# Attention kernel: two heads share one block-diagonal product back to rows, and small operations are spread over other steps

## The diff under test

The sum of high and low rows moves from the product to GpSimd. ScalarE stores a group as two copies of 64x384 (`HALF`) in place of one of 128x384 (`OS`), GpSimd adds them into one half of the rows of `OP` (`half_sum`), and when two heads have filled both halves, one product with a block-diagonal `EB` (144 columns) brings both back to rows. So L413 runs once a head in place of twice; so do the normalising product and the sums. The cluster dots of part 3 and the first two one-hot operations move into the last step of the head before. The store of the first group moves from step 4 to step 5. The last group of the last head stays single (`EBL`), and the one of the head before it gets a product of its own (`back_alone`).

```diff
@@ TensorE
-            def back(g, grp):
-                pe.wait_ge(os_done, HG * g + grp + 1)
+            def back(w, grp):
+                pe.wait_ge(sum_done, 2 * HG * w + HG + grp + 1)
+                pe.wait_ge(os_done, 4 * (HG * (w + 1) + grp))
                 for t in range(GT):
-                    last = nc.tensor.matmul(obank[:, t * HW:(t + 1) * HW], OS[:, t * P:(t + 1) * P],
-                                            EB[:, bass.ds(g % H, 1), :].rearrange("p a w -> p (a w)"), start=True, stop=True)
+                    last = nc.tensor.matmul(obank[:, 2 * t * HW:2 * (t + 1) * HW], OP[:, grp, t * P:(t + 1) * P],
+                                            EB[:, bass.ds(2 * (w % (H // 2)), 2), :].rearrange("p a w -> p (a w)"), start=True, stop=True)
                 last.then_inc(back_done, 1)
+            def back_first_half():
+                pe.wait_ge(sum_done, HG * PAIRED + 1)
+                pe.wait_ge(xo_done, HEADS - 1)
...
                         if i == 0:
                             if not before:
                                 prep_part(h + 1, 1 - par, 2)
-                            if not far:
                                 prep_part(h + 1, 1 - par, 3)
-                            if before:
+                            else:
                                 values(h - 1, 1 - par, 1, 0)
...
-                            if before:
-                                back(h - 1, 1)
+                            if not start:
+                                back(w - 1, par)
...
-                        else:
-                            back(h, 0)
-                            if not end:
-                                prep_part(h + 2, par, 2)
+                            if far:
+                                back_alone()
+                        elif not end:
+                            prep_part(h + 2, par, 2)
+                            prep_part(h + 2, par, 3)
...
             last_values(0, 0, GT - 1)
+            back_first_half()
             last_values(1, GT - 1, GT)
@@ ScalarE
             def store(g, grp):
                 act.wait_ge(pv_done, HG * g + grp + 1)
-                nc.scalar.activation(OS[:, :], obank[:, 0:GT * P], ACT.Copy).then_inc(os_done, 1)
+                if needed(HG * g + grp - 1):
+                    act.wait_ge(sum_done, HG * g + grp - 1)
+                for n in range(2):
+                    nc.scalar.activation(HALF[grp][:, n, :], obank[n * D:(n + 1) * D, 0:GT * P], ACT.Copy).then_inc(os_done, 1)
...
-                        if i == 4:
+                        if i == 5:
                             store(h, 0)
@@ GpSimd
+            def half_sum(g, grp):
+                y = HG * g + grp
+                pool.wait_ge(os_done, 2 * y + 2)
...
+                at = (g % 2) * D
+                nc.gpsimd.tensor_tensor(OP[at:at + D, grp, :], HALF[grp][:, 0, :], HALF[grp][:, 1, :], ALU.add).then_inc(sum_done, 1)
...
                 if g > 1:
-                    operands(g)
+                    highs(g)
+                    half_sum(g - 2, 0)
+                    lows(g)
...
                 mask_rows(g)
+                if g > 1:
+                    half_sum(g - 2, 1)
@@ VectorE
                         if i < 2 and before and not far:
-                            for m in ((0, 1, 2), (3, 4))[i]:
+                            for m in ((2,), (3, 4))[i]:
                                 one_hots(h + 1, m)
...
-                        if before and i == 1:
-                            inverse_sums(h - 1, 1 - par, 1)
-                        if before and i == 2:
-                            normalise(h - 1, 1)
-                        if i == 4:
-                            inverse_sums(h, par, 0)
+                        if i == 2 and not start:
+                            normalise(w - 1, par)
+                        if i == 5 and not end:
+                            one_hots(h + 2, 0)
+                            one_hots(h + 2, 1)
+                        if par and i == 3:
+                            inverse_sums(w, 0)
+                        if par and i == 5:
+                            inverse_sums(w, 1)
...
-            normalise(HEADS - 1, 0)
-            dve.wait_ge(xo_done, GROUPS - 1)
-            inverse_sums(HEADS - 1, 1, 1)
+            normalise_alone()
+            normalise(HP - 1, 0, 1, PS[:, 3, :])
...
+            dve.wait_ge(xo_done, HEADS)
+            follows(nc.vector.tensor_tensor(LG[:, JT:NT, :], LG[:, JT:NT, :], XO[:, JT:NT, of_head(H - 2)], ALU.add))
```

More of the change, by code:

```diff
@@ L4 @@
 from contextlib import ExitStack
-F32, F32R, BF16, I32 = mybir.dt.float32, mybir.dt.float32r, mybir.dt.bfloat16, mybir.dt.int32
+F32, F32R, BF16, I32, U16 = mybir.dt.float32, mybir.dt.float32r, mybir.dt.bfloat16, mybir.dt.int32, mybir.dt.uint16
 ALU = mybir.AluOpType
@@ L31 @@
 GROUPS = HEADS * HG
+MASKS = 3
+PAIRED = HEADS - 1
 OPS = 6
@@ L38 @@
 SQUARES = 2 * JT
-ONEHOTS, SHIFTED = 23, 38
+ONEHOTS, SHIFTED = 25, 40
 WHY = "counts and offsets of a partition of the tokens"
@@ L91, in program @@
         tok_now = sb("tok_now", [P, 2], I32)
-        table = sb("table", [1, 3, E], I32)
+        table = sb("table", [1, 3, E, 2], U16)
         ready_n = EQ[0:1, 3, 0:1].bitcast(I32)
@@ L118, in program @@
         EB = esb("EB", [P, H, HW])
-        zeros = esb("zeros", [P, 2 * XW])
+        EBL = esb("EBL", [P, HW])
         QK = [esb(f"QK{i}", [P, JT, 2, D]) for i in range(2)]
@@ L128, in program @@
         PTH = [esb(f"PTH{i}", [P, JT, GT * P], F32R) for i in range(2)]
-        PTL = [esb(f"PTL{i}", [P, JT, GT * P], F32R) for i in range(2)]
+        with nc.sbuf_tensor("ebuf", [E, DM], F32) as ebuf, nc.sbuf_tensor("edup", [E, H, 2, D], F32) as edup:
+            pass
+        PTL = [esb(f"PTL{i}", [P, JT, GT * P], F32R) for i in (1, 0)][::-1]
         OS = esb("OS", [P, GT * P])
+        with nc.sbuf_tensor("zeros", [P, 2 * XW], F32) as zeros:
+            pass
+        HALF = [esb(f"HALF{i}", [D, 2, GT * P]) for i in range(HG)]
+        OP = esb("OP", [P, HG, GT * P])
         NM = esb("NM", [P, 2, JT])
         SM = esb("SM", [P, 2, JT, 2])
-        RS = esb("RS", [P, GT])
+        RS = esb("RS", [P, HG, GT, 2])
         AMX, AM2 = esb("AMX", [P, 2 * JT]), esb("AM2", [P, 2 * JT])
@@ L182, in program @@
         os_done, rs_done, xo_done, last_part = sem("os_done"), sem("rs_done"), sem("xo_done"), sem("last_part")
+        sum_done = sem("sum_done")
         raw_in = [[sem(f"raw_in{n}_{i}") for i in range(4)] for n in range(2)]
@@ L207, in program @@
         prep, obank = PS[:, 6, :], PS[:, 7, :]
+        oh_ps = PS[:, 6, :].bitcast(BF16)[:, 0:S]
         cbank = pt_bank[0][:, 0:P]
-        oh_ps = PS[:, 6, :].bitcast(BF16)[:, 0:S]
         half = [slice(0, 3 * P), slice(3 * P, S)]
@@ L272, in _ @@
             load_expert(0, 0)
+            sp.wait_ge(pool_ready, 8)
+            sp.dma_start(xs_dram[TOK:TOK + CH, :].rearrange("(r p) w -> p r w", p=P),
+                         zeros[:, :].rearrange("p (r w) -> p r w", r=2)).then_inc(zero_rows, 16)
             with sp.Fori(1, HP) as pr:
@@ L383, in scores @@
                 if i < 2:
-                    pe.wait_ge(oh_done, 3 * g + 2 + i)
+                    pe.wait_ge(oh_done, MASKS * g + 2 + i)
                 o = s_bank(i % 2)
@@ L391, in scores, with values @@
                 last.then_inc(s_done, 1)
-            def values(g, par, grp, part):
+            def values(g, par, grp, part, backs=0):
                 y = HG * g + grp
@@ L399, in values @@
                     if needed(y):
-                        pe.wait_ge(xo_done, y)
+                        pe.wait_ge(os_done, 2 * y)
+                    if needed(backs):
+                        pe.wait_ge(xo_done, backs)
                 for kt in range(3 * part, 3 * part + 3):
@@ L407, in values, with back_alone, steps @@
                     last.then_inc(pv_done, 1)
-            def back(g, grp):
-                pe.wait_ge(os_done, HG * g + grp + 1)
+            def back(w, grp):
+                pe.wait_ge(sum_done, 2 * HG * w + HG + grp + 1)
+                pe.wait_ge(os_done, 4 * (HG * (w + 1) + grp))
                 for t in range(GT):
-                    last = nc.tensor.matmul(obank[:, t * HW:(t + 1) * HW], OS[:, t * P:(t + 1) * P],
-                                            EB[:, bass.ds(g % H, 1), :].rearrange("p a w -> p (a w)"), start=True, stop=True)
+                    last = nc.tensor.matmul(obank[:, 2 * t * HW:2 * (t + 1) * HW], OP[:, grp, t * P:(t + 1) * P],
+                                            EB[:, bass.ds(2 * (w % (H // 2)), 2), :].rearrange("p a w -> p (a w)"), start=True, stop=True)
                 last.then_inc(back_done, 1)
-            def steps(h0, start=False, end=False):
+            def back_alone():
+                pe.wait_ge(sum_done, HG * PAIRED)
+                for t in range(GT):
```

(137 more changed lines are left out.)

20 lines of the change are left out of this document (7 added, 13 removed).

## What the kernel has to compute

```python
# 1. attention, B=2, H=8, S=768, D=64, 16 clusters; a query sees only keys of its own cluster
q_assign = argmax(q_n @ c_n.T); k_assign = argmax(k_n @ c_n.T)      # per head
mask = q_assign[:, :, :, None] == k_assign[:, :, None, :]
scores = where(mask, (q @ k.T) / sqrt(D), -1e9)
attn = exp(scores - max(scores)); attn /= attn.sum(-1) + 1e-9
x = (attn @ v) with the heads side by side                          # 1536 x 512
# 2. mixture of 8 experts, one expert a token (argmax of xn @ en.T / tau): relu(x @ w1[e]) @ w2[e], times the gate
# 3. x @ w_in (512 x 2048), a rational function of it, @ w_out
```

## Where the time went without the edit

| what | value |
|---|---|
| measured time | 774.72 us (774.29 to 776.34) |
| span of the profiled execution | 772.8 us |
| PE busy, whole span | 752.0 us (97%) |
| 78 to 111 us (about two heads) | PE 33.00, PEld 31.26, DVE 28.58, ACT 26.43, POOL 23.48 us busy of 33.00; granted clock 1.00 |
| 280 to 300 us (end of attention, router) | PE 15.24, DVE 16.76, ACT 10.25, POOL 8.76 us busy of 20.00; granted clock 0.77 |

### One profiled run, no edit

The page is one execution under the profiler, slowest core; times in us unless marked ns, Lnnn a source line. Parts: engine busy times, 40 slices in busy tenths (PEclk is TensorE's granted clock), DMA queues, the critical chain, the costliest instruction groups (busy, mean ns, idle before and its releaser), DMA issues.

```text
span 772.8 us, 15710 instructions
## 1 busy us (share of the span) xinstructions
PE 752.0 (97%) x5382; PEld 697.2 (90%) x5386; DVE 602.7 (78%) x1011; ACT 462.5 (60%) x887; POOL 374.2 (48%) x346
## 2 busy tenths in 40 slices
PE   8899999999999988999999999999999999999996
PEld 4799999999999866999999999989899999999995
DVE  5788888888888988675676765799977777778774
ACT  5778887788777871222212222468776767667672
POOL 3867767776566207654243542947232323223232
PEclk9999999999999997999999999999999999999999
DMA  9411112111140058367544676600000000000000
GB/s 260 115 32 32 41 32 49 31 31 41 31 153 1 1 201 308 100 228 247 203 160 158 223 248 207 229 1 1 1 28 1 28 1 27 1 0 27 0 27 27
DMA packets 70147, 68.27 MB, mean 88 GB/s; under 512 B 31704, under 2 KB 55128, under 8 KB 70112
## 3 DMA queue, kind: packets, MB, share of 16 engines
q1 hardware_dynamic: 67104, 60.31, 24.7%
q0 software_dynamic: 2080, 7.29, 2.5%
q10 hardware_dynamic: 928, 0.23, 0.1%
HBM read 56.99 MB, written 10.83 MB: 88 GB/s over the span
## 4 chain that ended last, share of the span: by engine, by line
PE 55%; issue 23%; POOL 9%; DVE 7%; ACT 3%; DMA 2%; POOLq 0%; SPq 0%; ACTq 0%; DVEq 0%
PE PS L430 8%; PE PS L563 8%; PE PS L565 7%; PE PS L564 7%; POOL HL L1012 6%; PE PS L404 4%; PE PS L405 4%; PE PS L389 4%; PE PS L390 4%; PE PS L371 3%; PE PS L413 2%; POOL xs_dram L984 2%; POOL out L1021 1%; PE PS L363 1%; PE PS L559 1%
## 5 line engine op out<-in xcount | busy, mean ns | idle before, releaser
L563 PE MATMUL PS<-XH,w_high 128*128 128x256 f32 x640 | 182.5, 285 | 1.5 <-DVE XL L1305 1.4
L565 PE MATMUL PS<-XH,w_low 128*128 128x256 f32 x640 | 182.3, 285 | 0.0
L564 PE MATMUL PS<-XL,w_high 128*128 128x256 f32 x640 | 182.3, 285 | 0.0
L913 POOL TENSOR_SCALAR w_high<-w_raw 128x1024 fp32r<-128x1024 f32 x80 | 105.1, 1335 | 94.6 <-DMA w_raw<-in_moe_w 80.3
L1012 POOL TENSOR_TENSOR HL<-U,HH 128x512 fp32r<-128x512 f32 x48 | 63.0, 1312 | 174.5 <-ACT HH L849 174.5
L563 PEld LDWEIGHTS PS<-XH,w_high 128*128 128x128 f32 x640 | 124.0, 194 | 4.7 <-DVE w_low L1135 2.3
L564 PEld LDWEIGHTS PS<-XL,w_high 128*128 128x128 f32 x640 | 124.0, 194 | 1.7
L565 PEld LDWEIGHTS PS<-XH,w_low 128*128 128x128 f32 x640 | 123.9, 194 | 0.0
L1151 DVE TENSOR_TENSOR PTL<-PS,PTH 128x384 fp32r<-128x384 f32 x192 | 98.0, 552 | 32.0 <-ACT PTH L734 31.6
L1135 DVE TENSOR_TENSOR w_low<-w_raw,w_high 128x1024 fp32r<-128x1024 f32 x77 | 110.5, 1462 | 1.3 <-issue 1.1
L734 ACT ACTIVATE PTH<-PS 128x384 fp32r<-128x384 f32 x192 | 83.6, 489 | 42.6 <-PE PS L430 41.9
(11 more groups left out here) (211 smaller groups left out, 1672.7 us busy)
## 6 DMA issues: line engine op xcount, KB each, us to landing
w_raw<-in_moe_w SPq DMA_DIRECT2D x64, 512.0 KB, 7.5
xs<-xs_dram SPq DMA_DIRECT2D x8, 578.0 KB, 3.8
w_raw<-in_moe_w_in SPq DMA_DIRECT2D x8, 512.0 KB, 7.7
w_raw<-in_moe_w_out SPq DMA_DIRECT2D x8, 512.0 KB, 6.1
QK<-in_q SPq DMA_DIRECT2D x16, 192.0 KB, 3.1
V<-in_v SPq DMA_DIRECT2D x16, 192.0 KB, 2.4
QK<-in_k SPq DMA_DIRECT2D x15, 192.0 KB, 3.3
x_dram<-XO SPq DMA_DIRECT2D x1, 1728.0 KB, 7.2
```

The lines of the kernel that those rows point to most:

```text
L563: nc.tensor.matmul(o, wh, xh, start=first, stop=False)
L564: nc.tensor.matmul(o, wh, xl, start=False, stop=False)
L565: return nc.tensor.matmul(o, wl, xh, start=False, stop=last)
L913: return nc.gpsimd.tensor_scalar(HIGH[par][:, p, :], RAW[par][:, p, :], 1.0, 0.0, ALU.mult, ALU.add)
```

## Forecast, written ahead of the run

TensorE was taken to bound the attention stage, ScalarE following closely. Terms: -3.0 us saved, +1.0 at the stage's end, +0.5 small copies, sum -1.5 us; forecast 773.2 us, between 768.0 and 776.8.

## Measured

The kernel now needs 1.5% more time.

The changed kernel takes 787.17 us (median of 4 runs, 785.8 to 787.89) against 775.28 us for the kernel before beside it: ratio 1.0148, 95% interval 1.0131 to 1.0165. It is slower by about 11.9 us; the spans of the profiled executions are 785.6 and 772.8 us.

A forecast was written before the change was run, and what follows sets the result against it.

The forecast's parts named there:

- the second store copy: Step 2 on ScalarE: occupies it about 0.39 us, the step grows by that, leaving about 0.2 us a head, 3 us in all.
- the moved dots and one-hot operations: Moved into the last step of the head before: only rearranges, no cost counted.
- GpSimd's additions: Two a head of about 1.0 us each on GpSimd; its queue idles 3.1 us a head, so they fit.
- two products become one: TensorE, each head: 0.62 and 0.68 us become about 0.72, about 0.6 us less a head, some 9 us over fifteen heads.
- The other store: ScalarE: the store that moves behind an exponential should be hidden; no cost counted.
- 1 us more in the tail: End of the attention stage: TensorE loses perhaps 1 us on a product waiting for the normalising of the head before.
- 0.5 us of small copies: Both ends of the attention stage: more small copies cost about 0.5 us.
- The other side: ScalarE's delay reaches further steps or additions delay next head's scores, 0.3 us a head more: about 778 us; slower given 0.18.

## Review

### Why the prediction was wrong

The forecast was 773.2 us, a small gain or none; the changed kernel takes 787.17 us against 775.28 (ratio 1.0148). Of the 13.4 us between the forecast difference (-1.5) and the measured one (+11.9), up to 10 are the main cause below, about 3 the second store copy, and the rest lies at the ends of the attention stage.

**The main cause.** The forecast put two things at nothing: the moved dots and one-hot operations ("only rearranges") and GpSimd's additions, because GpSimd's queue idles 3.1 us a head ("so this fits"). This was the step that failed. The additions do fit, but VectorE and GpSimd wait for each other, and this costs between 8.6 and 10 us. A VectorE operation whose two inputs both lie in SBUF, started while GpSimd runs a subtraction with two SBUF inputs, ended 0.21 to 0.22 us after that subtraction in all four kernels where the pair met, whenever it had started: the multiply lasted 1.66, 1.59, 0.68 and 1.39 us in place of 0.36. In the odd heads of the changed kernel it is the other one-hot operation with two SBUF inputs, the comparison, that is held in this way, for 1.33 us. Behind it on VectorE stands a row maximum that the next exponential needs, and the next transposes need the exponential; in an even head of the changed kernel these waits are 1.29 and 1.24 us. The new addition of 1.0 us pushes the subtraction to a later time, and the moved operations bring the multiply to an earlier one, so that a pair that used to pass in turn now meets. With the small operands of the two one-hot operations in PSUM, the arithmetic and the order left alone, the changed kernel took 777.22 us, 10 of the 12 us less. By the starts of the heads in the two traces 8.6 us of this lie in the attention stage, where the wait is. Another 1.7 us lie behind the router, in the expert stage, where one more wait for a chunk of rows differs between the traces; that this part is the same wait isn't shown, and the four executions of the changed kernel differ by as much (785.8 to 787.89 us). With GpSimd's addition put behind the subtractions it took 782.03 us. Each half of the change was enough by itself to lose the old order: with the dots and one-hot operations back in their old place and the additions kept it took 790.56 us, and with the dots and one-hot operations moved on the kernel before, without the additions, 788.49 us. In the last of these VectorE also waited for the dots, and how much is the wait for GpSimd is open.

The Trainium skill states this in "SBUF — State Buffer", section "Who interferes with whom": a VectorE instruction with two SBUF inputs contends with a GpSimd instruction that reads SBUF, the one that issues second stands still until the other has finished, and with at most one SBUF input (outside VectorE's two-port performance modes) there is no contention. These traces agree: 1.66 us against 0.34 us for the same multiply with one input in PSUM, in the middle of a subtraction.

**What TensorE saves.** The forecast had two products become one, about 0.6 us a head: about right. The product was read at 0.79 us (0.72 was forecast) in place of 0.62 + 0.68. With the two operands in PSUM and one store copy left out, a head took 15.6 to 15.7 us against 16.19, and the whole kernel 769.87 us; half of its attention outputs lack their low part, so this is a measurement and not a kernel to use.

**What ScalarE gives back.** The forecast had the second store copy cost 0.39 us in step 2, so that about 0.2 us a head stay, 3 us in all: the mechanism was right, the size wrong. It costs 0.60 us; 0.39 us was the distance from a store to the copy behind it when there was one store. With both copies kept and the two operands in PSUM a head took 16.19 us, exactly as before, step 2 having grown from 2.47 to between 3.0 and 3.1 us and swallowed the gain of step 0. With the second copy of every second group left out as well, the kernel went from 777.22 to 769.87 us. The other store, moved behind an exponential, was hidden as forecast: step 5 stays at 2.62 us and step 0 loses the full 0.66 us of the dots. So the paired product brought nothing in this form, even with the contention gone.

**The ends of the stage.** The forecast had perhaps 1 us more in the tail and 0.5 us of small copies. From the last transposes to the router's choices it takes 1.5 us more, TensorE waiting 1.15 us for GpSimd's last addition and not, as was forecast, for the normalising; the first head begins 0.56 us later. Head 15, at 14.5 us against 13.2 up to its last transposes, wasn't foreseen; it stays at 14.5 with the contention gone, and falls to 13.9 with one store copy. With the two operands in PSUM these ends cost 3.3 us (0.4, 1.4 and 1.5), of which 0.7 us come back behind the router; this is what leaves that kernel at 1.0029 of the kernel before.

**The other side.** The forecast did name a delay of the next head's scores by the additions, 0.3 us a head and 778 us. The delay came another way, through VectorE's one-hot operations, and cost 0.6 us a head on average (16.80 against 16.19).

### What to carry to other kernels

Idle time on VectorE and on GpSimd isn't free for both at once: before work is added to one or an operation is moved on the other, find those VectorE operations with two SBUF inputs and see in the timeline what GpSimd does at that moment, above all where a value on the critical path queues behind them. One small operand in PSUM made such an operation immune here (0.34 us, 10 us in the whole kernel). And when TensorE is saved work by splitting a PSUM read in two, price the copies in the step where they stand: at 0.60 us the second copy ate a saving of about 0.6 us.

### What the runs showed that was not expected

- The lengths of an unchanged instruction tell of contention sooner than the table of waits, which doesn't name it: the multiply's three lengths (minimum, median, maximum) were 346, 504 and 2006 ns after, 357, 357 and 647 ns before, and 342, 343 and 353 ns with an operand in PSUM. As busy time it made VectorE look busier (613.9 against 602.7 us), although it had fewer instructions (970 against 1011).
- The contention depends on chance order. After the change odd heads let the multiply slip in just ahead of the subtraction, which then lasted 1.92 to 1.93 us in place of 1.84, and it was the comparison that was held, 1.33 us; in the even heads the multiply met the subtraction in full. So head lengths alternated, 16.46 and 17.15 us, for one and the same code.
- GpSimd needn't have two SBUF inputs itself. In the even heads of the changed kernel the comparison met an operation of GpSimd with one (the high parts of the values, L980), took 0.40 us in place of 0.36 and ended 0.20 us after it.
- Two copies of 64 rows cost ScalarE more than one of 128 rows by a whole copy: each was 483 ns on average, against 492 ns for all 128 rows.
